# The angles' rounding on ScalarE, and copies and low parts of the next batch at other places

## What was changed

The add that rounds the angles goes from VectorE to ScalarE (`rounded`), as an activation with a bias. The first of them, and the fraction made from it, stand ahead of the values of the second half. The angles' banks change order, and with them the chunks that wait. The copies of the next x (`xx` and its high parts) are split and spread over ScalarE's program, with the table of the sigmoid loaded between them and the table of the angles loaded ahead of the later roundings; one tap's three sums of the second half go behind the values of the first; GpSimd makes the low parts of the next x in two halves, the second behind the first half's gated low parts. `bias` has a third column that holds ROUND.

```diff
-        bTheta = [banks[i] for i in (6, 7, 0, 3, 4, 5)]
+        bTheta = [banks[i] for i in (0, 6, 7, 3, 4, 5)]
         bOut = [banks[i] for i in (1, 2, 0, 6, 7, 3)]
...
-                    if later(b) and c in (CH - 1, CH):
-                        pe.wait_ge(gv_done, b * U - U + (1 if c == CH - 1 else U))
+                    if later(b) and c in (0, CH):
+                        pe.wait_ge(gv_done, b * U - U + (1 if c == 0 else U))
...
-                    if more and c == CH - 1:
-                        pe.wait_ge(tfrac, b * NC + NC + CH)
+                    if more and c in (CH - 1, CH):
+                        pe.wait_ge(tfrac, b * NC + NC + (1 if c == CH - 1 else CH))
                     if more and c == NC - 1:
                         pe.wait_ge(tfrac, b * NC + NC + CH + 1)
...
+            def copy_xx(b, c):
+                act.wait_ge(xt_ps, b * NC + c + 1)
+                nc.scalar.activation(chunk(xx, c), bXT[c % 2][:, 0:C], ACT.Copy).then_inc(xx_done, 1)
+
+            def high_x(b, th):
+                if th == 0:
+                    act.wait_ge(x_in, b * 16 + 16)
+                for i in range(th * KT, (th + 1) * KT):
+                    nc.scalar.activation(x_part(b, i, 0), half(xt, i), ACT.Copy).then_inc(xth_done, 1)
+
+            def rounded(b, c):
+                n = c % CH
+                act.wait_ge(th_ps, b * U + c + 1)
+                if c >= CH:
+                    act.wait_ge(zl_done[0], b * NC + n + 1)
+                    act.wait_ge(zl_done[1], b * NC + n + 1)
+                elif later(b):
+                    act.wait_ge(cv, (TAPS - 1) * b * U)
+                nc.scalar.activation(chunk(cos_t, n), bTheta[c][:, 0:C], ACT.Identity, bias=bias[:, 2:3]).then_inc(trnd, 1)
...
-            def trigs(b, th):
+            def trigs(b, th, begun):
                 c = th * CH
+                for n in range(c + (th == 0 and begun), c + CH):
+                    rounded(b, n)
                 trig(b, c)
...
                     first_tap(b, 0)
                     high_x2(b, 1)
                     if more:
-                        copy_xt(b + 1, 0)
+                        high_x(b + 1, 0)
+                        copy_xx(b + 1, 0)
+                        copy_xx(b + 1, 1)
                     first_tap(b, 1)
+                    if more:
+                        copy_xx(b + 1, 2)
+                        nc.scalar.preload_act_table_set(GATED_TABLES)
+                        copy_xx(b + 1, 3)
                     sigmoid(b, 0)
                     if more:
-                        copy_xt(b + 1, 1)
+                        copy_xx(b + 1, 4)
+                        copy_xx(b + 1, 5)
                     high_gated(b, 0)
+                    if more:
+                        high_x(b + 1, 1)
                     sigmoid(b, 1)
+                    if more:
+                        rounded(b + 1, 0)
                     high_gated(b, 1)
                     if more:
-                        trigs(b + 1, 0)
+                        angle_tables()
+                        trigs(b + 1, 0, True)
                     copy_out(b, 0)
                     if more:
-                        trigs(b + 1, 1)
+                        trigs(b + 1, 1, True)
                     copy_out(b, 1)
...
-                nc.vector.tensor_scalar(chunk(cos_t, n), bTheta[c][:, 0:C], ROUND, None, ALU.add).then_inc(trnd, 1)
                 dve.wait_ge(trnd, b * NC + c + 1)
                 nc.vector.scalar_tensor_tensor(chunk(sin_t, n), chunk(cos_t, n), ROUND, bTheta[c][:, 0:C],
                                                ALU.subtract, ALU.subtract).then_inc(tfrac, 1)
...
                 if more:
-                    conv(b, 1, (1, 2))
+                    conv(b, 1, (1,))
                 values(b, 0)
-                conv(b, 1, (3, 4) if more else range(1, TAPS))
+                conv(b, 1, range(2 if more else 1, TAPS))
+                if more:
+                    dve.wait_ge(cv, (TAPS - 1) * (b * U + U))
+                    turns(b + 1, 0)
                 values(b, 1)
...
-                if more:
-                    low_x(b + 1)
-                for i in range(U):
-                    pool.wait_ge(gh_done, b * U + i + 1)
-                    nc.gpsimd.tensor_tensor(half(uu[1], i), half(gatec, i), half(uu[0], i).bitcast(F32),
-                                            ALU.subtract).then_inc(gl_done, 1)
+                for th in range(2):
+                    if more and th == 0:
+                        low_x(b + 1, (0,))
+                    for i in range(th * KT, (th + 1) * KT):
+                        pool.wait_ge(gh_done, b * U + i + 1)
+                        nc.gpsimd.tensor_tensor(half(uu[1], i), half(gatec, i), half(uu[0], i).bitcast(F32),
+                                                ALU.subtract).then_inc(gl_done, 1)
+                    if more and th == 0:
+                        low_x(b + 1, (1,))
```

More of the change, by code:

```diff
@@ L63 @@
 ANGLE_TABLES = "trig_and_small"
+GATED_TABLES = "sigmoid_and_others"
 TS = 32
@@ L87, in mixer @@
         ident = sb("ident", [P, P])
-        bias = sb("bias", [P, 2])
+        bias = sb("bias", [P, 3])
         sel = sb("sel", [P, B * H])
@@ L802, in copy_xt @@
                 for c in range(th * CH, (th + 1) * CH):
-                    act.wait_ge(xt_ps, b * NC + c + 1)
-                    nc.scalar.activation(chunk(xx, c), bXT[c % 2][:, 0:C], ACT.Copy).then_inc(xx_done, 1)
+                    copy_xx(b, c)
+            def copy_xx(b, c):
[15 more added lines that the diff above has]
+                nc.scalar.activation(chunk(cos_t, n), bTheta[c][:, 0:C], ACT.Identity, bias=bias[:, 2:3]).then_inc(trnd, 1)
             def trig(b, c):
@@ L895, in blocks @@
                 for th in range(2):
-                    trigs(b0, th)
+                    trigs(b0, th, False)
                 if b0 == 0:
@@ L1183, in low_cos, with trig @@
                                         ALU.subtract).then_inc(zl_done[1], 1)
-            def trig(b):
-                for c in range(CH):
+            def trig(b, first):
+                for c in range(first, CH):
                     turns(b, c)
@@ L1245, in mix @@
                 if more:
-                    conv(b, 1, (1, 2))
+                    conv(b, 1, (1,))
                 values(b, 0)
-                conv(b, 1, (3, 4) if more else range(1, TAPS))
+                conv(b, 1, range(2 if more else 1, TAPS))
+                if more:
+                    dve.wait_ge(cv, (TAPS - 1) * (b * U + U))
+                    turns(b + 1, 0)
                 values(b, 1)
             def blocks(b0):
-                trig(b0)
+                trig(b0, 0)
                 if b0 == 0:
@@ L1257, in blocks @@
                 mix(b0, True)
-                trig(b0 + 1)
+                trig(b0 + 1, 1)
                 with dve.Fori(b0 + 1, b0 + B - 1) as b:
                     mix(b, True)
-                    trig(b + 1)
+                    trig(b + 1, 1)
                 mix(b0 + B - 1, False)
@@ L1360, in low_sin, with low_x @@
                                             ALU.subtract).then_inc(zl_done[0], 1)
-            def low_x(b):
-                for i in range(U):
+            def low_x(b, ths=range(2)):
+                for i in range(ths[0] * KT, (ths[-1] + 1) * KT):
                     pool.wait_ge(xth_done, b * U + i + 1)
@@ L1401, in before @@
                 nc.gpsimd.memset(bias[:, 1:2], 1.0)
+                nc.gpsimd.memset(bias[:, 2:3], ROUND)
                 nc.gpsimd.memset(carry[:, :], -1.0).then_inc(c_set, 1)
```

## The program it belongs to

```python
theta = x @ w_theta
cos_t, sin_t = (np.cos(theta), np.sin(theta))
zr = x * cos_t
zi = x * sin_t
yr = np.einsum('ts,bsd->btd', w_tok_r, zr)
yi = np.einsum('ts,bsd->btd', w_tok_i, zi)
u = x + yr + yi
x2 = u + np.maximum(u @ w_ch, 0.0)
...
for k in range(K):                                   # K = 5 taps over the tokens
    gate_pre += conv_w[k][None, None, :] * xp[:, k:k + S, :]
gate = 1.0 / (1.0 + np.exp(-gate_pre))
val = x2 @ w_val
return (gate * val @ w_out).astype(np.float32)
```

## Where the time went without the edit

| what | value |
|---|---|
| time, median of 3 | 621.88 us |
| time of the profiled execution | 621.81 us |
| span of the profile | 620.1 us |
| PE busy | 549.3 us (89%) |
| DVE busy | 391.4 us (63%) |
| ACT busy | 342.9 us (55%) |
| POOL busy | 235.0 us (38%) |
| mean granted TensorE clock | 0.954 |
| granted clock, 528 to 530, 530 to 532, 532 to 534 us | 0.86, 0.50, 0.79 |
| PE busy in 524 to 526, 526 to 528, 528 to 530 us | 2.00, 0.00, 0.91 us |

### One profiled run, no edit

One profiled execution on the slowest core, in us unless ns is written; L12 is line 12 of the kernel. 1 busy time (PEld: TensorE's weight loads), 2 busy tenths in 40 slices (PEclk: granted clock), 3 DMA queues, 4 the chain that ended last, 5 costly groups with the idle time before them and its releaser, 6 DMA issues.

```text
span 620.1 us, 10004 instructions
## 1 busy us (share of the span) xinstructions
PE 549.3 (89%) x3738; PEld 501.5 (81%) x3738; DVE 391.4 (63%) x573; ACT 342.9 (55%) x560; POOL 235.0 (38%) x197
## 2 busy tenths in 40 slices
PE   1629999999999998899999889998799997899984
PEld 0227878787788787789999789998799996899984
DVE  3557888888888766238705995129981179921491
ACT  6458787787877775544605584137661165811343
POOL 1323251606233243712526742136631165311531
PEclk9959999999999899759999999999999999899989
DMA  9510878380817363001002011020010020110002
GB/s 271 110 45 32 284 169 261 93 209 25 228 51 178 110 171 103 1 1 38 1 2 77 0 38 40 0 77 2 0 70 8 3 73 0 39 38 1 1 0 81
DMA packets 62617, 45.45 MB, mean 73 GB/s; under 512 B 51056, under 2 KB 57200, under 8 KB 62320
## 3 DMA queue, kind: packets, MB, share of 16 engines
q1 hardware_dynamic: 62576, 44.91, 25.5%
HBM read 35.40 MB, written 9.44 MB: 72 GB/s over the span
## 4 chain that ended last, share of the span: by engine, by line
PE 71%; DVE 13%; issue 7%; ACT 6%; DMA 1%; POOL 0%; DVEq 0%; POOLq 0%; SPq 0%; ACTq 0%
PE bank L478 12%; PE bank L479 12%; PE bank L480 12%; DVE gate L1226 7%; PE bank L293 7%; PE bank L305 7%; PE bank L333 5%; PE bank L315 4%; PE bank L338 3%; PE bank L366 3%; PE bank L354 3%; PE bank L369 2%; DVE gate L1234 1%; DVE x L1170 1%; DMA im<-a_im_dram 1%
## 5 line engine op out<-in xcount | busy, mean ns | idle before, releaser
L1335 POOL TENSOR_TENSOR kk<-kk,tb 128x384 f32<-128x384 f32 x24 | 29.3, 1219 | 143.4 <-ACT tb L652 143.1
L1207 DVE TENSOR_TENSOR x<-bank,xt 128x384 f32<-128x384 f32 x24 | 13.4, 558 | 106.0 <-PE bank L480 106.0
L1226 DVE SCALAR_TENSOR_TENSOR gate<-x,cw,gate 128x384 f32<-128x384 f32 x96 | 76.9, 864 | 0.0
L834 ACT ACTIVATE uh<-x 128x384 fp32r<-128x384 f32 x24 | 12.4, 524 | 110.8 <-DVE x L1207 104.3
L305 PE MATMUL bank<-qt,kt 96*128 96x128 f32 x384 | 56.5, 294 | 7.1 <-DVE kt L1020 4.2
L1372 POOL TENSOR_TENSOR ul<-x,uh 128x384 fp32r<-128x384 f32 x24 | 24.3, 1015 | 99.3 <-ACT uh L834 99.0
L305 PEld LDWEIGHTS bank<-qt,kt 96*128 96x128 f32 x384 | 49.9, 203 | 10.8 <-ACT qt L674 5.0
L1359 POOL TENSOR_TENSOR zsl<-x,zsh 128x384 fp32r<-128x384 f32 x24 | 28.3, 1192 | 59.1 <-ACT zsh L820 59.1
L478 PE MATMUL bank<-wtrh,zch 128*128 128x384 f32 x144 | 48.3, 335 | 0.8 <-DVE zcl L1182 0.5
L479 PE MATMUL bank<-wtil,zsh 128*128 128x384 f32 x144 | 48.1, 334 | 0.0
L480 PE MATMUL bank<-wtih,zsl 128*128 128x384 f32 x144 | 48.1, 334 | 0.0
(11 more groups left out here) (152 smaller groups left out, 1625.2 us busy)
## 6 DMA issues: line engine op xcount, KB each, us to landing
re<-a_re_dram SPq DMA_DIRECT2D x8, 576.0 KB, 3.8
im<-a_im_dram SPq DMA_DIRECT2D x8, 576.0 KB, 4.9
kk<-k_dram SPq DMA_DIRECT2D x8, 576.0 KB, 5.9
qq<-q_dram SPq DMA_DIRECT2D x8, 576.0 KB, 7.9
vv<-v_dram SPq DMA_DIRECT2D x8, 576.0 KB, 6.3
x_dram<-gate SPq DMA_DIRECT2D x16, 288.0 KB, 4.2
xt<-x_dram SPq DMA_DIRECT2D x4, 1152.0 KB, 5.3
out_dram<-gate SPq DMA_DIRECT2D x8, 576.0 KB, 3.0
```

The costliest lines, as they stand in the source:

```text
L1226: nc.vector.scalar_tensor_tensor(half(gatec, i), x2c[:, m, th * TH + n:th * TH + n + TH], cw[:, m, n:n + 1], half(gatec, i), ALU.mult, ALU ...
L1335: last = nc.gpsimd.tensor_tensor(kk[:, hs, 0, :], kk[:, hs, 0, :], one(tb, c), ALU.mult)
```

## On the chip

Slower: a run takes 0.66% more time than it did.

Over 20 runs each the changed kernel took 626.9 us (620.54 to 630.67), the kernel before 622.56 us (616.22 to 627.53). The ratio is 1.0066, 95% interval 1.0035 to 1.0098: 0.66% slower, about 4 us.

What follows compares the result with a forecast made beforehand. TensorE was taken to bound the dense part, with VectorE's last tap behind its waits at each change of batch. The next mix 0.5 us later, three times 0.5 = 1.5 us, gave 623.3 us, 80% range 617 to 628.

Steps and rivals of the forecast that it cites:

- The best case of the prediction: Sines and ScalarE's queue lag less, the new wait shrinks from 3.4 to about 1 us, 6 us given back: 615 us.
- the new wait: TensorE, at a change of batch, would want the fourth fraction at 535.6 and wait about 3.4 us for it.
- the first two waits: TensorE's waits for a copy of the next x (about 1.7 us) and GpSimd's low parts should nearly vanish.
- the chain that starts at the last tap: From VectorE's last tap at 524.48 us to the next mix: about 540.1 us before, 540.6 us after.
- the third output product: TensorE, third change of batch: it would start at 526.2 us instead of 529.1.
- the sines: ScalarE, after high parts, table load and two roundings: they start some 1.8 us later than before.
- 0.5 us later than before: Start of the next mix at a change of batch, at 540.6 us; three times 0.5 = 1.5 us.
- The fourth fraction: Made after ScalarE's fourth rounding at 538.4 us: near 539.0 us, against 537.10 + 0.56 before.
- No edit makes that moment earlier: VectorE works without a gap up to the end of its last tap, at 524.48 us.
- the number of falls: Clock fell to 0.50 at one of three changes of batch; may do so more or less often, about 2 us each.

## Afterwards

### Why the prediction was right in its direction, and where its sum fell short

The forecast was 623.3 us from 621.88, within 617 to 628, slower by 1.5 us at three changes of batch. 626.9 us was measured against 622.56, 0.66% slower (0.35 to 0.98%). So the direction was right and the size was not: 1.5 us is 0.24%, and about 4 us came. The most probable outcome was put at a difference within 0.5% (chance 0.48); what came lies in the class of slower by over 0.5%, which had 0.28. That 626.9 lies within the range owes more to its width of 11 us than to the sum. The best case of the prediction, 6 us given back, is 615.9 us from 621.88, and not the 615 that it names.

**Main cause.** At each change of batch the time runs from the last tap of VectorE through values, high parts, table load, roundings, sines and output copies to the fourth rounded angle, and ScalarE does nearly all of it in one line. The change put 1.7 us of delay ahead of the values, and two roundings between load and sines. The sixth output product starts 14.8 us after the last tap, and the next batch begins at full clock 16.5 us after it where it was 15.7. That costs 0.8 to 0.85 us at each of the three, and behind the new wait that it makes the clock fell at two of them, 1.6 us each (batches of 86.25 us against 84.65 without a fall there). With the values made ahead of the first fraction, and nothing else altered, it started after 13.4 to 13.5 us and the kernel took 619.28 us against 619.32 of before (ratio 1.0002, 0.9974 to 1.0030); with the table load moved into ScalarE's idle gap alone, also 13.45 us and a ratio of 1.0012. Either takes the loss, or nearly all of it, away, and in both runs the wait for the fourth rounded angle is under 0.5 us and no fall of the clock follows it.

**What ends the stretch.** The prediction said that the first two waits would go and bring nothing, since the chain that starts at the last tap ends it. They went, and the end came no sooner. The prediction placed the third output product 1.7 us after the last tap; 1.75 us was measured. It placed the sines 1.8 us later: the load began 530.18 - 526.52 = 3.66 us after the last tap against 527.50 - 524.48 = 3.02 before, and with the roundings behind it the first sine began 6.3 us after the last tap against 4.3, so 2.0 us.

**The mis-sized term.** "0.5 us later than before" at each change of batch was 0.85 us. The fourth fraction was put 14.5 us after the last tap (539.0 - 524.48), and it was there at 14.8; ScalarE's line was some tenths longer than counted (its output copies were put at 12.2 us and began at 12.4). With copies, low parts and taps at their old places, and the rounding on ScalarE with the first fraction ahead of the values, the first batch, all of it at full clock, took 83.63 us against 82.78.

**The step that failed.** "No edit makes that moment earlier" was true, but the sum took it as fixed, and it came later: the taps behind the last sum of x2 took 19.4 us at all three changes of batch where before two of three took 18.3. The change of batch that was read for the forecast was the third, the one that had 19.3 before. Whether a tap is long goes with what GpSimd does beside it. In the trace of before a tap took 0.60 us at least and 1.38 at most, a low part of the next x 1.01 us at least, 1.33 in the median and 3.01 at most. Beside the low parts of 1.33 us the taps took 1.36 to 1.38 us, beside those of 3.01 us they took 0.60. The Trainium skill, page "SBUF — State Buffer", section "Who interferes with whom", says that a VectorE instruction with two SBUF inputs and a GpSimd instruction that reads SBUF contend for a shared port pair, which is an exclusive lock, so that whoever comes second is blocked. The trace agrees in kind: the instructions of one engine lengthen beside those of the other, and at the low parts of 3.01 us it is GpSimd's alone. With copies, low parts and taps put back together two of three changes of batch had 18.3 us again, with the rounding still on ScalarE. No run moved the low parts alone, so that their new place is the reason of the 1.06 us is read from the traces and not shown by an experiment.

**The new wait and the clock.** A new wait of about 3.4 us was forecast for the fourth fraction; 1.89, 0.73 and 1.98 us were measured. The difference is the clock: from its third output product to its arrival at the sixth TensorE needed 11.2, 12.4 and 11.1 us, where 9.4 had been counted at full clock. The windows of TensorE's busy time at the third change of batch after:

```profile
526.00:528.00 2.00, 0.00 (x0) 0.00 (x0) 0.86 (x2) 1.54 (x4) 0.00 (x0) 1.00 0.00 0
528.00:530.00 2.00, 1.73 (x5) 1.73 (x6) 1.61 (x4) 1.28 (x3) 0.69 (x1) 0.51 0.00 0
530.00:532.00 2.00, 2.00 (x9) 2.00 (x9) 0.00 (x0) 1.97 (x4) 2.00 (x3) 0.64 0.00 0
...
540.00:542.00 2.00, 0.65 (x3) 0.65 (x4) 1.64 (x3) 2.00 (x6) 0.20 (x1) 0.92 0.40 146
542.00:544.00 2.00, 2.00 (x8) 2.00 (x7) 1.59 (x4) 2.00 (x5) 0.00 (x0) 0.50 0.41 149
544.00:546.00 2.00, 2.00 (x11) 2.00 (x10) 1.81 (x3) 2.00 (x6) 1.06 (x1) 0.73 0.04 8
```

The columns are the window, its length, busy time of PE, PEld, DVE, ACT and POOL, the granted clock, and the share and rate of the DMA. TensorE idled 3.66 us, and the clock was granted at half (1.2 of 2.4 GHz) for about 3.4 of the next 4 us (0.51 and 0.64 in 528 to 532 us); what that cost came out of the wait that followed, and so cost nothing. Then it idled 1.98 us, and the second fall had nothing behind it to hide in: 1.6 us. The prediction left the number of falls open, at about 2 us each. It counted before one fall in three and did not add any for the new wait, though the wait was its own. In the two experiments that cut the wait to between 0.31 and 0.48 us, no fall followed it, and the six batches are within 0.6 us of each other (83.26 to 83.82).

**The sum.** 3 x 0.85 for the chain, 2 x 1.06 for the taps, 2 x 1.60 for the clock behind the second wait, less the third batch's own fall before, 85.34 - 82.78 - 1.06 = 1.50: 6.4 us, against 6.25 in the two profiles. The two terms of the clock are themselves read off as differences of batches, so the check that counts is the batch without them (84.69 by the sum, 84.65 measured). By the ratio the kernels differ by about 4 us, and two profiles can't say how often each fall comes. That it differs between executions the times show: the shortest of the changed kernel, 620.54 us, had a mean granted clock of 0.952, the longest, 630.67 us, one of 0.940.

### What to carry to other kernels

An engine that leaves half its time free over the span can still have none in the stretch that counts: ScalarE was busy 55%, and had 1.17 us free between the last tap and the fourth rounding, 13 us later. So moving work to it is costed on the chain that ends the stage, from the last event that nobody can move. On such a chain the order within one engine is worth as much as the work: a 1.28 us table load belongs in a gap in which its engine waits, and a short instruction that must wait for another engine does not belong ahead of three that need not.

### What was not expected of the hardware

- The table load cost what its row says, 1.28 us: the next activation starts 0.01 to 0.02 us behind its end (530.18 + 1.28, then 531.48). The Trainium skill, page "ScalarE: Activation LUTs", section "What ACT_TABLE_LOAD costs", has the same 1.28 us for the load and another 1.38 us of drain at every switch of sets. No such time shows here: high parts end at 530.17 and the load starts at 530.18. Moving it off the chain brought 1.4 us, not 2.66. The measurement decides.
- One of GpSimd's subtractions (128 x 384) took 3.01 us beside VectorE's taps, the quickest of the same kind 1.01 us, so it may have stood behind more than one tap of 0.60 us.
- Waits of TensorE of 3.66 to 3.69 us were each followed by a stretch at half clock in the changed kernel, and the 3.09 us at the third change of batch before was too, while 2.03 us at the first two was not. But the second waits of 1.89 and 1.98 us in the changed kernel were, and the one of 0.73 us was not. With the rounding adds back on VectorE a wait of 3.15 us was followed by none and one of 2.85 us was. In the last batch, which no edit touched, a wait of 2.71 us was followed by none before and one of 2.67 us by a fall after: the length of the last wait alone does not tell. No run here was made to separate what does.
